# First weights by columns, paired unsplit products, and a new order in a fused attention and feed-forward kernel

**Profile.** The page is one execution under the profiler, slowest core; times in us unless marked ns, Lnnn a source line. Parts: engine busy times, 40 slices in busy tenths (PEclk is TensorE's granted clock), DMA queues, the critical chain, the costliest instruction groups (busy, mean ns, idle before and its releaser), DMA issues.

```text
span 341.5 us, 8520 instructions
## 1 busy us (share of the span) xinstructions
PE 329.3 (96%) x3157; PEld 307.5 (90%) x3157; DVE 247.7 (73%) x529; ACT 141.5 (41%) x343; POOL 87.2 (26%) x179
## 2 busy tenths in 40 slices
PE   6988998999999999999999999999999999999996
PEld 6867767998999899999899999899999999998996
DVE  4999789899998787598876598687696522775222
ACT  2216865545374312374322275412274412754110
POOL 5653001638501172200360310344320100100100
PEclk9999999999999999999999999999999999999999
DMA  9958726814234410353511643240000100000101
GB/s 153 221 131 241 231 72 192 178 54 64 55 51 80 78 46 2 45 70 44 125 23 17 98 53 48 59 82 2 2 2 2 45 3 2 0 1 3 46 2 46
DMA packets 89251, 22.79 MB, mean 67 GB/s; under 512 B 83423, under 2 KB 87674, under 8 KB 89210
## 3 DMA queue, kind: packets, MB, share of 16 engines
q1 hardware_dynamic: 87984, 21.84, 31.6%
q10 hardware_dynamic: 1226, 0.41, 0.6%
HBM read 19.87 MB, written 2.36 MB: 65 GB/s over the span
## 4 chain that ended last, share of the span: by engine, by line
PE 82%; DVE 6%; issue 4%; ACT 2%; DMA 2%; POOL 2%; DVEq 0%; SPq 0%; ACTq 0%; POOLq 0%
PE hid L640 12%; PE hid L641 11%; PE hid L644 11%; PE acc L652 7%; PE acc L653 6%; PE acc L660 3%; PE acc L1530 3%; PE acc L659 3%; PE pair_a L1443 2%; PE pair_a L652 2%; PE y_ps L1488 2%; PE pair_a L653 2%; PE pair_b L660 2%; PE pair_b L653 2%; PE pair_b L652 2%
## 5 line engine op out<-in xcount | busy, mean ns | idle before, releaser
L1102 ACT ACTIVATE g_hi<-hid 128x256 fp32r<-128x256 f32 x58 | 22.2, 384 | 95.1 <-PE acc L660 81.5
L640 PE MATMUL hid<-xc_hi,w_hi 128*128 128x256 f32 x216 | 55.0, 286 | 2.1 <-DVE g_lo L1362 1.3
L1362 DVE SCALAR_TENSOR_TENSOR g_lo<-hid,g_hi 128x256 fp32r<-128x256 f32 x58 | 24.1, 417 | 40.2 <-ACT g_hi L1102 40.2
L641 PE MATMUL hid<-xc_hi,w_lo 128*128 128x256 f32 x216 | 53.0, 277 | 0.0
L1123 DVE SCALAR_TENSOR_TENSOR cg<-h_all,cols,cg 128x256 f32<-128x256 f32 x96 | 46.9, 489 | 6.2 <-ACT cg L1065 5.4
L640 PEld LDWEIGHTS hid<-xc_hi,w_hi 128*128 128x128 f32 x216 | 40.6, 188 | 5.3 <-issue 2.5
L641 PEld LDWEIGHTS hid<-xc_hi,w_lo 128*128 128x128 f32 x216 | 40.6, 188 | 0.0
L652 PE MATMUL acc<-w_hi,g_hi 128*128 128x384 f32 x116 | 40.0, 344 | 0.0
L653 PE MATMUL acc<-w_lo,g_hi 128*128 128x384 f32 x116 | 39.1, 337 | 0.0
L640 PE MATMUL hid<-x_hi,win_hi 128*128 128x258 f32 (+1 forms) x144 | 38.4, 295 | 0.4 <-ACT x_hi L1014 0.3
L641 PE MATMUL hid<-x_hi,win_lo 128*128 128x258 f32 (+1 forms) x144 | 36.7, 283 | 0.0
(11 more groups left out here) (199 smaller groups left out, 769.4 us busy)
## 6 DMA issues: line engine op xcount, KB each, us to landing
v_in<-in_v SPq DMA_DIRECT2D x12, 192.0 KB, 3.1
lent<-in_moe_w_ch SPq DMA_DIRECT2D x6, 384.0 KB, 4.5
lent<-in_moe_w_in SPq DMA_DIRECT2D x6, 256.0 KB, 4.6
lent<-in_moe_w_out SPq DMA_DIRECT2D x4, 384.0 KB, 7.5
w_two<-in_w SPq DMA_DIRECT2D x6, 192.0 KB, 6.2
k_two<-in_k SPq DMA_DIRECT2D x6, 192.0 KB, 4.6
bv<-in_k SPq DMA_DIRECT2D x6, 192.0 KB, 3.3
ruk<-in_r SPq DMA_DIRECT2D x6, 192.0 KB, 3.3
```

What stands on the lines that cost most here:

```text
L640: pe.matmul(out_ps, wh, xh, start=i == 0, stop=False)
L641: pe.matmul(out_ps, wl, xh, start=False, stop=False)
L1102: act.activation(relu_parts(n, j)[0], hid[j % 2][:, 0:GP], ACT.Relu)\
L1362: dve.scalar_tensor_tensor(out=low, in0=hid[j % 2][:, 0:GP], scalar=0.0, in1=high.bitcast(F32), op0=ALU.max, op1=ALU.subtract).then_inc(s_ ...
```

**Timings so far.**

| what | value |
|---|---|
| median of three runs | 344.51 us (344.26 to 344.54) |
| profiled execution | 343.25 us, span of the profile 341.5 us |
| TensorE (PE) busy | 329.3 us, 96% of the span |
| VectorE (DVE) busy | 247.7 us, 73% |
| ScalarE (ACT) busy | 141.5 us, 41% |
| GpSimd (POOL) busy | 87.2 us, 26% |
| chain that ended last | PE 82%, DVE 6%, issue 4%, ACT 2%, DMA 2%, POOL 2% |

**Reference program.**

```python
for t in range(S):                                   # attention, per head
    cur = einsum('bhd,bhe->bhde', u * k[t], v[t])
    y[t] = einsum('bhd,bhde->bhe', r[t], state + cur)
    state = w[t][..., None] * state + einsum('bhd,bhe->bhde', k[t], v[t])
x = y.reshape(B, S, 384)
h = maximum(x @ w_in, 0)                             # 384 -> 1024
conv_out = sum(conv_w[i] * shifted(h, i - 1) for i in range(3))    # along the sequence
x = (h * sigmoid(conv_out)) @ w_out                  # 1024 -> 384
xn = (x - mean(x)) / sqrt(var(x) + 1e-6) * g_ln
out = x + maximum(xn @ w_ch1, 0) @ w_ch2             # 384 -> 1536 -> 384
```

**Change tried.** The first weights, w_in, come in four pieces of 256 columns over all rows, instead of six of 512 columns over a third of the rows; block j of group 0 now waits for piece j // 2, and only two pieces are split before group 0. The first tile of w is loaded by two queues, four heads each, and copied in two halves. In group 0 the products with raw w_out follow the blocks of `hidden` in pairs (RAW_AFTER). In groups 4 and 5 the operands x_hi and x_lo lie in rows of 256 elements, with the last element of a tile written straight into the group that wants it, where before they were read from rows of 258 at offset 2. The buffers are laid out anew, with unused gaps between some of them, and FIRST and AFTER have another order in many places; the cut diff shows its beginning.

```diff
-        x_hi = [sb(f"x_hi{s}", [P, KD, WIN], F32R) for s in range(WSLOTS)]
-        x_lo = [sb(f"x_lo{s}", [P, KD, WIN], F32R) for s in range(WSLOTS)]
...
+        x_hi0 = sb("x_hi0", [P, KD * WIN], F32R)
+        h_kept = sb("h_kept", [P, JF, 2])
+        sb("gap0", [P, 8])
+        x_hi1 = sb("x_hi1", [P, KD * WIN], F32R)
+        h_all = sb("h_all", [P, HBUFS * WIN])
+        sb("gap1", [P, 64])
...
+        def x_of(pair, g):
+
+            row = WIN if begins(g) else GP
+            return pair[g % WSLOTS][:, 0:KD * row].rearrange("p (a n) -> p a n", a=KD)
...
+        def tile_columns(n):
+
+            g, b = n // G, n % G
+            skip = 0 if begins(g) or b else 1
+            first = 1 + b * P if begins(g) else b * P - 1 + skip
+            return slice(first, first + P - skip), slice(skip, P)
...
-                    for c in range(0, n, n // 2):
-                        for a in range(KD):
-                            yield (hi[:, a, c:c + n // 2], lo[:, a, c:c + n // 2],
-                                   rows_of[:, a, c:c + n // 2], None)
+                    for c in range(0, n, n // 4):
+                        yield hi[:, :, c:c + n // 4], lo[:, :, c:c + n // 4], rows_of[:, :, c:c + n // 4], None
...
-            last = {"in": (N_IN // 2 if j < JF // 2 else N_IN) - 1, "out": N_IN + j // 2,
+            last = {"in": j // 2, "out": N_IN + j // 2,
...
-        FIRST = [("load_w", 0), ("ru", 0), ("scan1", 0), ("load_v", 0), ("scan2", 0), ("w", 0), ("load_k", 0),
-                 ("r", 0), ("load_w", 1), ("load_w", 2), ("middle", 0), ("fetch", 0), ("fetch", 1),
-                 ("load_k", 1), ("load_r", 1), ("load_r", 2), ("fetch", 2), ("mid", 0), ("load_w", 3),
-                 ("ruk", 0), ("scan1", 1), ("k", 0), ("load_v", 1), ("bv", 0), ("scan2", 1), ("sums", 0),
...
-                 ("sums", 2), ("weights", 0), ("x", 1), ("mask", 2), ("weights", 1), ("middle", 2),
-                 ("weights", 2), ("weights", 3), ("load_r", 3), ("fetch", 16), ("weights", 4), ("kv", 1),
-                 ("fetch", 17), ("x", 2), ("fetch", 18), ("y", 1), ("weights", 5), ("fetch", 19), ("fetch", 6),
-                 ("fetch", 7), ("sc", 2), ("y", 2)]
+        RAW_AFTER = {4: (0, 1), 6: (2, 3), 8: (4, 5), 9: (6,), 10: (7,)}
+
+        FIRST = [("load_w", 0), ("scan1", 0), ("load_v", 0), ("scan2", 0), ("middle", 0), ("w", 0),
+                 ("load_k", 0), ("load_w", 1), ("load_w", 2), ("fetch", 0), ("fetch", 1), ("r", 0),
+                 ("load_k", 1), ("load_r", 1), ("fetch", 2), ("load_r", 2), ("mid", 0), ("ru", 0),
+                 ("load_w", 3), ("ruk", 0), ("scan1", 1), ("k", 0), ("load_v", 1), ("sums", 0), ("bv", 0),
+                 ("w", 1), ("mask", 0), ("ke", 0), ("ru", 1), ("ruk", 1), ("load_k", 2), ("scan2", 1),
...
+                 ("x", 1), ("mask", 2), ("load_r", 3), ("fetch", 14), ("weights", 0), ("kv", 1), ("fetch", 15),
+                 ("load_w", 4), ("fetch", 4), ("y", 1), ("fetch", 16), ("middle", 2), ("sc", 2), ("weights", 1),
+                 ("fetch", 5), ("x", 2), ("y", 2), ("fetch", 17)]
...
+            ("hidden", 0, 1): [("weights", 2)],
+            ("hidden", 0, 2): [("weights", 3), ("fetch", 6), ("fetch", 8)],
...
-                    if j >= 3:
-                        yield "project", g, j - 3
+                    for i in RAW_AFTER.get(j, ()) if g == 0 else (j - 3,) if j >= 3 else ():
+                        yield "project", g, i
...
+                    if item == ("load_w", 0):
+                        sp.dma_start(w_dec[0][:, 0:H // 2, 0:D],
+                                     w[0, 0:H // 2, 0:P, :].rearrange("h s d -> s h d")).then_inc(ld_w[0], 16)
+                        return
...
+            act.dma_start(w_dec[0][:, H // 2:H, 0:D], w[0, H // 2:H, 0:P, :].rearrange("h s d -> s h d"))\
+               .then_inc(ld_w[0], 16)
...
-                    act.activation(by_half(wz, 1), turn_halves(item), ACT.Copy).then_inc(s_wz, 1)
+                    if n == 0:
+                        for f, done in ((0, s_wz0), (1, s_wz)):
+                            act.activation(wz[:, f, 0:RUN].rearrange("p (a s) -> p a s", a=PAIRS)[:, :, 1:STEP],
+                                           turn_halves(item)[:, :, f, :], ACT.Copy).then_inc(done, 1)
+                    else:
+                        act.activation(by_half(wz, 1), turn_halves(item), ACT.Copy).then_inc(s_wz, 1)
...
-                    new = slice(0 if begins(n) else 2, WIN)
-                    last = hidden_passes(pe, hid[j % 2][:, 0:WIN - new.start],
+                    size = WIN if begins(n) else GP
+                    last = hidden_passes(pe, hid[j % 2][:, 0:size],
...
-                                           x_hi[s][:, a, new], x_lo[s][:, a, new]) for a in range(KD)],
+                                           x_of(x_hi, n)[:, a, :], x_of(x_lo, n)[:, a, :]) for a in range(KD)],
```

More of the change, by code:

```diff
@@ L115, in rwkv_mlp_kernel @@
         state = [sb(f"state{i}", [P, PAIRS, 2 * D]) for i in range(2)]
-        x_hi = [sb(f"x_hi{s}", [P, KD, WIN], F32R) for s in range(WSLOTS)]
-        x_lo = [sb(f"x_lo{s}", [P, KD, WIN], F32R) for s in range(WSLOTS)]
-        h_all = sb("h_all", [P, HBUFS * WIN])
-        cg = sb("cg", [P, (HBUFS + 2) * GP])
-        h_sb = [h_all[:, i * WIN:(i + 1) * WIN] for i in range(HBUFS)]
-        c_sb = [cg[:, i * GP:(i + 1) * GP] for i in range(HBUFS)]
-        g_sb = [cg[:, (HBUFS + i) * GP:(HBUFS + i + 1) * GP] for i in range(2)]
-        rows = g_sb[0][0:TAPS * JF + KD, 0:P]
[L127 to L132, removed]
         stats = sb("stats", [P, G, 6])
@@ L137, in rwkv_mlp_kernel, with begins, ends, right_edge @@
         rstd = sb("rstd", [P, G])
-        xc_hi, xc_lo = sb("xc_hi", [P, KD, GP], F32R), sb("xc_lo", [P, KD, GP], F32R)
-        h_kept = sb("h_kept", [P, JF, 2])
+        less = sb("less", [P, 1])
+        x_hi0 = sb("x_hi0", [P, KD * WIN], F32R)
[4 more added lines that the diff above has]
+        sb("gap1", [P, 64])
+        g_hi = [sb(f"g_hi{i}", [P, GP], F32R) for i in range(2)]
+        g_lo = [sb(f"g_lo{i}", [P, GP], F32R) for i in range(2)]
+        cg = sb("cg", [P, (HBUFS + 2) * GP])
+        x2 = sb("x2", [P, G, DM])
+        raw_piece = sb("raw", [P, PIECE])
+        sb("gap2", [P, 16])
+        x_lo0 = sb("x_lo0", [P, KD * WIN], F32R)
+        sb("gap3", [P, 24])
+        xc_hi, xc_lo = sb("xc_hi", [P, KD, GP], F32R), sb("xc_lo", [P, KD, GP], F32R)
+        x_lo1 = sb("x_lo1", [P, KD * WIN], F32R)
+        def begins(g):
+            return g < FIRST_LAG or g * G % SEQ == 0
+        def ends(g):
+            return g < FIRST_LAG - 1 or (g + 1) * G % SEQ == 0
+        def x_of(pair, g):
+            row = WIN if begins(g) else GP
+            return pair[g % WSLOTS][:, 0:KD * row].rearrange("p (a n) -> p a n", a=KD)
+        def right_edge(g):
+            return slice(WIN - 1, WIN) if begins(g) else slice(GP - 1, GP)
+        def tile_columns(n):
[3 more added lines that the diff above has]
+            return slice(first, first + P - skip), slice(skip, P)
+        x_hi, x_lo = (x_hi0, x_hi1), (x_lo0, x_lo1)
+        h_sb = [h_all[:, i * WIN:(i + 1) * WIN] for i in range(HBUFS)]
+        c_sb = [cg[:, i * GP:(i + 1) * GP] for i in range(HBUFS)]
+        g_sb = [cg[:, (HBUFS + i) * GP:(HBUFS + i + 1) * GP] for i in range(2)]
+        rows = g_sb[0][0:TAPS * JF + KD, 0:P]
+        xc = cg[:, 0:G * DM].rearrange("p (b n) -> p b n", b=G)
         a_hi, a_lo = g_hi, g_lo
-        less = sb("less", [P, 1])
         stage = [x2[:, :, :].rearrange("p a n -> p (a n)"), cg[:, 0:PIECE], h_all[:, 0:PIECE],
-                 sb("raw", [P, PIECE])[:, :], *(t[:, :] for t in lent)]
+                 raw_piece[:, :], *(t[:, :] for t in lent)]
         RAW, AFTER_GATING = 3, (1, 2)
@@ L257, in emptied @@
             used = [i for i in range(NP) if SLOT[i] == slot]
+            if not used:
+                return []
             return [(s_whi, used[-1] + 1)] + lows(used[-1] + 1)
         def read_from(slot, n):
-            assert max(i for i in range(NP) if SLOT[i] == slot) < n
+            assert all(i < n for i in range(NP) if SLOT[i] == slot)
             return emptied(slot)
@@ new lines, in rwkv_mlp_kernel @@
+        AFTER = {
+            ("conv", 0, 0): [("middle", 3), ("fetch", 7)],
+            ("hidden", 0, 1): [("weights", 2)],
+            ("hidden", 0, 2): [("weights", 3), ("fetch", 6), ("fetch", 8)],
+            ("gate", 0, 1): [("load_k", 4)],
+            ("gate", 0, 5): [("load_v", 4)],
+            ("project", 0, 2): [("fetch", 9), ("ru", 3), ("fetch", 10), ("weights", 4), ("weights", 5)],
+            ("conv", 0, 7): [("weights", 6)],
+            ("gate", 0, 7): [("fetch", 11), ("fetch", 18)],
+            ("project", 0, 5): [("load_r", 4)],
+            ("project", 0, 6): [("weights", 7), ("w", 3)],
[3 rows of a table added]
+            ("hidden2", 0, 1): [("mid", 3), ("ruk", 3), ("load_w", 5)],
```

(78 more changed lines are left out.)

111 lines of the change are left out of this document (50 added, 61 removed), and 2 rows, old and new, of the table AFTER.

**After the run.** Change in run time: +0.45%.

After the change the kernel takes 345.99 us (median of 20 executions, 343.29 to 346.67); the kernel before, run beside it, takes 344.37 us (20 executions, 342.75 to 345.5). The ratio is 1.0045, with a 95% interval of 1.0027 to 1.0064: the change made the kernel slower by 0.45%. The forecast was 341.8 us.

The account below looks back on a forecast made before the run. VectorE was taken to set the pace in the opening, with TensorE full from about 30 us. Gains of 0.8 + 0.5 + 1.0 + 0.4 = 2.7 us led from 344.5 to 341.8 us, range 339.8 to 343.9 us.

Parts of the forecast that it names:

- Step one: In the opening, TensorE's 1.6 us wait for the masked scores: the other order of sums and scans removes perhaps a third, 0.5 us.
- Step two: Before group 0, first weights in four pieces, only two split by then, taking work from saturated VectorE: 1.0 us net gain.
- Step three: At the head of the opening's chain, the 3.74 us first load of w, loaded and copied in halves: about 0.8 us back.
- Step four: In groups 4 and 5, rows of 256 make products over 256 instead of 258 columns, about 3 ns each: 0.4 us.
- Step five: Pairing the unsplit products in group 0 changes no amount of work: given nothing.
- The way to the other side: In group 0, late splits and paired products make TensorE wait 0.5 us per block, eight blocks: 345.8 us; slower had chance 0.13.

**Why the prediction was wrong.**

The forecast was 341.8 us, 2.7 us less; measured were 345.99 us against 344.37 us, a ratio of 1.0045 (1.0027 to 1.0064). Of the 4.2 us between the forecast and the measurement, 2.1 us go with TensorE's clock; the rest is gain that did not come.

**The main cause.** TensorE stands idle for 2.06 us in front of the transposes of r of tile 2, where it stood idle for 1.59 us before, and behind this stretch its granted clock falls to 0.50 (1.2 GHz), in the profiled execution from about 22 to 28.9 us. Eleven of 20 executions have the mean clock of that one, 0.99; they took 346.43 us, the eight at full clock 344.19 us. With twelve unused products in that stretch, which left the next real work where it was (20.94 against 20.99 us), all twelve executions kept the full clock and the kernel took 343.87 us, 2.1 us less. The same fall appears in the kernel before when six unused products are taken out: its wait grew to 2.28 us and the profile showed a mean clock of 0.66 from 20 to 30 us, as after the change. Seven of its ten executions were below full clock and three of these at 0.99, where without this edit 16 of 35 were below and three at 0.99; ten executions are too few to prove more than the picture. The Trainium skill, "TensorE: Matmul & The Clock Gate", Part 1, says that the gate which follows TensorE's activity has these two levels and none between, and that the same kernel can differ from run to run; the windows of 1 us show 1.00 and 0.50 and, where the clock turns, a mix, and the executions differ as told.

The clock is not all. With the clock kept, the changed kernel took 343.87 us, and the kernel before, timed beside it, 343.23 us in its 19 of 35 executions at full clock. So at full clock the change loses 0.64 us, where 2.7 us were to be gained.

**Step one, the wait that was to shrink by a third.** This is the step that failed. The new order was credited with taking 0.5 us off TensorE's wait of 1.6 us. What it did was to bring TensorE to that wait sooner: with the scans of tile 1 put behind the masked scores of tile 0, TensorE started the scores of tile 1 at 17.84 instead of 18.49 us. What it waits for next came only 0.18 us sooner (19.57 instead of 19.75 us), since VectorE waited until 17.45 us for GpSimd's bonus product and then had two scans and a state to do first. A gain in front of a wait became a longer wait. With this one step put back, the wait was 1.59 us again and the kernel took 344.47 us, with five of twelve executions still below full clock. That a longer wait could also cost clock was not in the sum at all: every window read before showed 1.00, but that was one execution, and 16 of 35 executions of the kernel before were below full clock too; no profile caught one of those, so where in them the clock fell is not shown.

**Step two, the first weights in four pieces: 1.0 us was counted as gained,** since VectorE, busy for 99% of the time there, makes fewer splits ahead of group 0. This failed as well: at full clock it was a loss. The first three pieces carry 384 KB each instead of 256 KB, and all three stand in the load queue ahead of v of tile 1, so GpSimd gets it at 20.4 instead of 19.4 us. Its product with u for tile 2 then runs beside two scans of VectorE, which take 1.07 and 1.43 us instead of 0.80 and 0.67 us, and TensorE gets the low part of the first x late. With the unused products in place and the third piece behind v of tile 1, the scans took 0.70 and 0.67 us, the first feed-forward product started 0.54 us sooner and the kernel took 343.30 us, 0.57 us less than with the unused products alone, and 1.00 times the kernel before (0.9978 to 1.0009). The Trainium skill, "SBUF — State Buffer", section "Who interferes with whom", states that a VectorE instruction with two inputs in SBUF contends with a GpSimd instruction that reads SBUF, and calls the shared port pair an exclusive lock. The trace agrees: such a scan takes 0.67 us alone and 1.43 us beside GpSimd's product, and the product 1.00 and 1.39 us. With the unused products in place, the first scan, GpSimd's product and the second scan start at 20.92, 21.49 and 22.01 us but end one after the other, at 22.09, 22.88 and 23.44 us. The size of the pieces was not varied by itself. Nor did the fewer splits shorten the opening: with the third piece moved, the first feed-forward product started at 29.74 us, and before the change at 29.81 us. TensorE's way there leads through VectorE's masked scores of tile 1 (19.80 and 19.75 us), and VectorE's splits all stand behind these, the first at 28.10 and 25.76 us. A busy share of 99% did not say which of VectorE's work TensorE waits for.

**Step three, the first w in halves: 0.8 us.** The load's piece of the chain fell from 3.74 to 3.27 us, by 0.47 us, and VectorE's first scan started 0.69 us sooner (5.80 instead of 6.49 us). By the first product with k the gain was gone, since VectorE then waited 0.69 us for the transposed k. With w loaded whole the scores of tile 1 came at 19.56 us, as with halves (19.57 us). That kernel took 345.16 us, and its five executions at full clock were slower than those of the changed kernel (medians of 345.13 and 344.19 us); why is open.

**Step four, rows of 256 in groups 4 and 5: 0.4 us.** The gain came, but not for the reason given. The price was the difference between products over 258 and over 256 columns, and these products have 256 columns before the change too (group 5 before: line, shapes, count, busy us and mean ns):

```profile
L644 PE MATMUL hid<-x_lo,win_hi 128*128 128x256 f32 x24 | 4.2, 281 | 0.0
```

What fell is the step from one product to the next at the same width, from 0.120 to 0.117 us in group 4 and from 0.120 to 0.113 us in group 5. Over 72 products in each group that is an estimated 0.7 us; the stretch from group 4's transposes to group 5's is 0.5 us shorter (43.91 instead of 44.41 us). That 0.4 us was near is luck. Whether the rows or the new places of the buffers did it was not separated.

**Step five, the pairs: nothing.** That was nearly right. With the unused products in place the kernel took 343.60 us with the products one by one and 343.87 us with pairs, a small loss in ranges that overlap.

**The way to the other side.** The prediction named group 0's gating as the danger, 0.5 us in each of eight blocks, and 345.8 us. The time came out near that, the reason did not: group 0's first block took 22.17 us instead of 21.76 us, 0.4 us in all. With the unused products, and so at full clock, it took 22.19 us, and 22.09 us with the products one by one, so the late splits are left as its likely reason; no run tests them alone.

**A wait that the sum did not have.** With the new order TensorE waits, at some 88 to 91 us, for the load of k of tile 5: 1.03 us after the change, 1.41 us with the unused products in place, 0.61 us with these and the products one by one, and not at all before. The stretch around it, from group 0's transposes to group 1's, is 59.89 us before and 60.27, 60.60 and 59.93 us in these three; without their waits all three lie between 59.2 and 59.3 us. So the wait costs its full length, and without it this stretch would be an estimated 0.6 us shorter than before. No run moved the load back.

**What the account comes to.** 345.99 us fall to 343.87 us with the clock kept, and to 343.30 us with the third piece moved too; the kernel before took 343.32 us beside that run. Between the profiles at full clock, before and with the unused products, the loss of 0.9 us adds up so: 0.5 us up to the first feed-forward product, 0.4 us in group 0's first block, 0.7 us from there to group 1's transposes, then 0.2 us gained up to group 4's and 0.5 us up to group 5's. Not settled is why one execution of the same kernel keeps the clock and another does not.

**What to carry to other kernels.**

Ask of every gain where the engine will stand that gets faster: if it comes sooner to a wait whose end does not move, the gain is a longer idle stretch, and on TensorE that stretch can cost more than it held: here it grew by 0.5 us, and the fall of the clock behind it cost 2.1 us. Look at the granted clock of many executions, not of one profile, before a wait of TensorE is called harmless, and fill such a stretch with unused products before tuning around it. When a load is made larger, look at what stands behind it in its queue, and at which instructions of VectorE and GpSimd come to lie side by side when it lands later. And after a new order, compare the waits of the engine that sets the pace over the whole kernel: here the load of k brought one of 1.0 to 1.4 us, far from the part that was to gain.

**What the runs showed of the hardware.**

- An idle stretch of 1.59 us left the mean clock at 0.998 or more in 19 of 35 executions of the kernel before; 2.06 us after the change in 8 of 20; 2.28 us, made in the kernel before, in 3 of 10. With the unused products it was 0.53 to 0.8 us in three kernels, and all 36 executions kept 0.998 or more.
- The clock can fall in the idle stretch or behind it. After the change it was 1.00 while TensorE stood idle from 19 to 21 us and in the next microsecond of work, and 0.50 behind that, although TensorE was then busy without a break. In the kernel before without six unused products it had fallen by 21 us (0.86 from 20 to 21 us), while TensorE stood idle until 21.22 us.
- Mean clocks of 0.99 and 0.994 were falls of different length to the same level, in the profiled executions: 0.50 from about 22 to 28.9 us after the change, and from about 21.3 to 24.8 us with the first w loaded whole.
- With the loads of k and r of tile 1 moved ahead of the weights, GpSimd's product with u started 2 us sooner (13.23 instead of 15.27 us) and the masked scores of tile 1 came no sooner (19.54 instead of 19.57 us): GpSimd's next product then ran beside a scan of VectorE, which took 1.43 instead of 0.68 us.
